# GpSimd takes 12 of 48 columns of a complex prefix product, and VectorE's next factor is copied into PSUM

**Trace summary.** The page is one execution under the profiler, slowest core; times in us unless marked ns, Lnnn a source line. Parts: engine busy times, 40 slices in busy tenths (PEclk is TensorE's granted clock), DMA queues, the critical chain, the costliest instruction groups (busy, mean ns, idle before and its releaser), DMA issues.

```text
span 607.8 us, 9995 instructions
## 1 busy us (share of the span) xinstructions
PE 511.6 (84%) x3888; PEld 498.1 (82%) x3888; DVE 387.0 (64%) x723; ACT 263.5 (43%) x520; POOL 81.2 (13%) x80
## 2 busy tenths in 40 slices
PE   0029833377999958999999999999999999999998
PEld 0029723266899946999999999999999999999997
DVE  4999999997877855889878876643134213502320
ACT  4932216296233353667766665652035014502220
POOL 2000036001000004116720020402100010010000
PEclk9999997679999976999999999999999999999999
DMA  8990000124976246677898655201000000000001
GB/s 318 351 222 5 1 0 1 45 113 171 256 170 149 53 145 224 203 242 253 262 300 276 237 189 181 79 1 52 28 2 0 14 27 0 1 27 13 2 1 39
DMA packets 63291, 70.71 MB, mean 116 GB/s; under 512 B 34976, under 2 KB 52768, under 8 KB 62736
## 3 DMA queue, kind: packets, MB, share of 16 engines
q1 hardware_dynamic: 57392, 59.87, 33.5%
q0 software_dynamic: 2880, 7.30, 4.0%
q10 hardware_dynamic: 2976, 2.96, 1.4%
HBM read 55.89 MB, written 14.22 MB: 115 GB/s over the span
## 4 chain that ended last, share of the span: by engine, by line
PE 71%; DVE 22%; DMA 4%; issue 2%; ACT 1%; SPq 0%; DVEq 0%; POOLq 0%
PE bank L1668 35%; PE pair L1758 12%; PE bank L1712 11%; PE bank L1509 2%; DVE arena L893 2%; DVE arena L991 2%; DVE arena L892 2%; DVE pair L993 2%; DVE arena L975 2%; DVE arena L933 2%; DVE arena L935 1%; PE bank L1535 1%; DVE arena L914 1%; PE bank L1554 1%; DMA arena<-in_a_im_dram 1%
## 5 line engine op out<-in xcount | busy, mean ns | idle before, releaser
L1416 DVE TENSOR_TENSOR HF<-arena,bank 128x384 f32<-128x384 f32 x48 | 26.6, 554 | 91.1 <-PE bank L1668 86.7
L1668 PE MATMUL bank<-XNT,WG 128*128 128x384 f32 x432 | 83.0, 335 | 0.0
L1668 PE MATMUL bank<-XNT,WV 128*128 128x384 f32 x432 | 82.6, 334 | 0.0
L852 ACT ACTIVATE arena<-bank 128x384 f32<-128x384 f32 x48 | 23.6, 492 | 134.7 <-PE bank L1668 134.6
L1668 PEld LDWEIGHTS bank<-XNT,WV 128*128 128x128 f32 x432 | 75.6, 188 | 0.0
L1758 PE MATMUL pair<-WO,HT 128*128 128x384 f32 x432 | 75.5, 334 | 0.0
L1668 PEld LDWEIGHTS bank<-XNT,WG 128*128 128x128 f32 x432 | 75.5, 188 | 0.0
L1758 PEld LDWEIGHTS pair<-WO,HT 128*128 128x128 f32 x432 | 74.9, 188 | 0.0
L1712 PE MATMUL bank<-W,HT 128*128 128x384 f32 (+1 forms) x384 | 69.2, 338 | 0.0
L1668 PE MATMUL bank<-XDT,W 128*128 128x240 f32 x576 | 66.7, 276 | 0.6 <-DVE HT L1330 0.6
L1440 PE MATMUL bank<-ident,arena 128*96 128x128 f32 x192 | 33.8, 357 | 39.6 <-POOL arena L478 23.9
(11 more groups left out here) (205 smaller groups left out, 842.7 us busy)
## 6 DMA issues: line engine op xcount, KB each, us to landing
S<-in_moe_w_dram SPq DMA_DIRECT2D x32, 768.0 KB, 6.3
kh_scratch<-arena SPq DMA_DIRECT2D x4, 1152.0 KB, 4.2
arena<-kh_scratch SPq DMA_DIRECT2D x6, 576.0 KB, 5.5
arena<-decay_scratch SPq DMA_DIRECT2D x14, 192.0 KB, 5.5
arena<-in_a_re_dram SPq DMA_DIRECT2D x4, 576.0 KB, 7.4
arena<-in_a_im_dram SPq DMA_DIRECT2D x4, 576.0 KB, 8.6
arena<-in_q_dram SPq DMA_DIRECT2D x4, 576.0 KB, 13.6
arena<-in_k_dram SPq DMA_DIRECT2D x4, 576.0 KB, 17.0
```

What stands on the lines that cost most here:

```text
L852: act.activation(SG[:, f % 2, :], bank[2 + f % 2][:, 0:TB], ACT.Silu)\
L1416: dve.tensor_tensor(HF[:, f % 2, :], SG[:, f % 2, :], bank[4 + f % 2][:, 0:TB], ALU.mult)\
L1668: last = pe.matmul(to, l, r, start=(n == 0), stop=(n == len(steps) - 1))
```

**Old kernel.**

| stretch, us | what | TensorE busy | VectorE busy | ScalarE busy | GpSimd busy | TensorE clock |
|---|---|---|---|---|---|---|
| 45.73 to 74.60 | first level | 27.85 | 28.39 | 7.93 | 0.00 | 1.00 |
| 74.60 to 112.47 | second level | 14.94 | 36.73 | 14.96 | 17.43 | 0.82 |
| 112.47 to 150 | k scaled, turned | 20.80 | 34.33 | 26.19 | 1.60 | 0.77 |
| 150 to 230 | scores, states, routing | 71.20 | 60.27 | 28.65 | 1.86 | 0.94 |
| 230 to 420 | experts | 188.29 | 139.54 | 113.76 | 48.28 | 0.98 |
| 420 to 607 | last layer | 184.86 | 50.80 | 44.80 | 8.91 | 1.00 |

**Task.**

```python
mag = np.sqrt(a_re * a_re + a_im * a_im)
scale = np.minimum(mag, 0.999) / (mag + 1e-06)
a_re_n, a_im_n = (a_re * scale, a_im * scale)       # (2, 8, 768, 48)
for t in range(S):
    new_re = ar * S_re - ai * S_im                  # S is 48 x 48 for each of 16 heads
    new_im = ar * S_im + ai * S_re
    S_re, S_im = (new_re + k_t v_t^T, new_im)
    y[:, :, t] = q_t^T S_re
x = moe(y)        # 1536 tokens x 384, 8 experts of width 1024, capacity 384, top 1
xn = x / sqrt(mean(x * x) + 1e-06) * rms_g
out = (silu(xn @ w_gate) * (xn @ w_val)) @ w_out    # 384 -> 1536 -> 384
```

**Patch.**

- In the first level VectorE works on columns 0 to 35 (`DV = 36`) and GpSimd on columns 36 to 47, each through the same 7 steps. GpSimd keeps its products in SBUF and starts its list of q rows afterwards; VectorE waits for GpSimd's part once, behind its own seventh step.
- For every step but the first, ScalarE copies the factor that VectorE will overwrite (`put_x`) into a PSUM buffer of two banks, one of two in turn, and VectorE reads it there. VectorE's first product goes to SBUF as before, its second one to PSUM (`pair`).
- PSUM is cut anew: two single banks and three pairs. Values are turned through bank 0 alone and scored into bank 1 alone: a group is turned only when the one before was copied out, and the first half of the scores is copied out before the second half is written.
- GpSimd and VectorE wait for q and k of a quarter through one semaphore. TensorE's matmul with zeros into bank 5 waits for the end of the first level.

```diff
--- before.py
+++ after.py
@@ -270,13 +270,19 @@
         gk = order[:, :, 2].bitcast(fp32)
         ssq, ms, rms, rr, fac = (region(51456 + n * NT, NT) for n in range(5))
 
-        bank = [ctx.enter_context(nc.psum_tensor(f"bank{i}", [P, 512], fp32)) for i in range(6)]
+        bank = [ctx.enter_context(nc.psum_tensor(f"bank{i}", [P, 512], fp32)) for i in range(2)]
+        twin = [ctx.enter_context(nc.psum_tensor(f"twin{i}", [P, 2, 512], fp32)) for i in range(2)]
         pair = ctx.enter_context(nc.psum_tensor("pair", [P, 2, 512], fp32))
-        bank += [pair[:, i, :] for i in range(2)]
+        bank += [t[:, i, :] for t in twin + [pair] for i in range(2)]
+
+        DV = 36
+        x_at = [t.rearrange("p k w -> p (k w)")[:, 0:2 * NB * DV].rearrange("p (n r d) -> p n r d", n=NB, r=2)
+                for t in (twin[0][:], twin[1][:], pair[:])]
+        by_block = A.rearrange("p (n j) r d -> p n j r d", j=JB)
 
         names = """consts_ready y_cleared v_loaded v_turned v_evac v_scored v_ready small_loaded squares_ready norm2_ready mag_ready log_done mag_inverse vec_chain
             inv_summed inv_ready
-            a_scaled prefix_prod prefix_done block_end q_scaled q_scaled_last k_half k_scaled inv_squares q_turned q_evac k_turned k_evac k_evac_late
+            a_scaled prefix_prod prefix_done block_end x_put rest_prod rest_done q_scaled q_scaled_last k_half k_scaled inv_squares q_turned q_evac k_turned k_evac k_evac_late
             ends_ready ends_stored min_ready min_turned safe_ready
             kh_stored kh_stored_last ks_turned ks_evac sc_done sc_masked sums_done statex_ready state_prod states_ready st_turned st_evac
             y_done y_evac y_turned x_evac tile_scored
@@ -292,8 +298,7 @@
             g_done v_done silu_ready hf_ready h2_high h2_ready o_done o_evac""".split()
         s = {n: sem(n) for n in names}
         a_loaded = [sem(f"a_loaded{p}") for p in range(NPC)]
-        q_loaded = [sem(f"q_loaded{p}") for p in range(NPC)]
-        k_loaded = [sem(f"k_loaded{p}") for p in range(NPC)]
+        qk_loaded = [sem(f"qk_loaded{p}") for p in range(NPC)]
         w1_loaded = [sem(f"w1_loaded{i}") for i in range(2)]
         w2_loaded = [sem(f"w2_loaded{i}") for i in range(2)]
         ks_loaded = [sem(f"ks_loaded{i}") for i in range(2)]
@@ -330,10 +335,10 @@
                 for half, src_a in ((0, a_re_c), (1, a_im_c)):
                     sp.dma_start(RAW[:, half, steps, :].rearrange("p i d -> p (i d)"),
                                  src_a[:, cols]).then_inc(a_loaded[p], 16)
-            for buf, src_a, done in ((qq, q_c, q_loaded), (kk, k_c, k_loaded)):
+            for buf, src_a in ((qq, q_c), (kk, k_c)):
                 for p in range(NPC):
                     sp.dma_start(buf[:, p * PS:(p + 1) * PS, :].rearrange("p i d -> p (i d)"),
-                                 src_a[:, p * PW:(p + 1) * PW]).then_inc(done[p], 16)
+                                 src_a[:, p * PW:(p + 1) * PW]).then_inc(qk_loaded[p], 16)
             sp.wait_ge(s["consts_ready"], 9)
             sp.dma_start(VV[:, :, 0:D], v_c).then_inc(s["v_loaded"], 16)
             for side in range(2):
@@ -471,9 +476,23 @@
                                     base=0, pattern=[[1, P]], channel_multiplier=-1))
             made(pool.iota(token_no[:], pattern=[[0, 1]], base=1, channel_multiplier=1,
                            allow_small_or_imprecise_dtypes=True))
+            pool.wait_ge(s["a_scaled"], NPC)
+            rest = [region(27648 + i * 2 * NB * (D - DV), NB, 2, D - DV) for i in range(2)]
+            for j in range(JB - 1):
+                x, y = by_block[:, :, j + 1, :, DV:D], by_block[:, :, j, :, DV:D]
+                for i in range(2):
+                    pool.tensor_tensor(rest[i], x, y[:, :, i:i + 1].broadcast_to([P, NB, 2, D - DV]), ALU.mult)\
+                        .then_inc(s["rest_prod"], 1)
+                pool.wait_ge(s["rest_prod"], 2 * j + 2)
+                pool.tensor_tensor(x[:, :, 0], rest[0][:, :, 0], rest[1][:, :, 1], ALU.subtract)\
+                    .then_inc(s["rest_done"], 1)
+                pool.tensor_tensor(x[:, :, 1], rest[0][:, :, 1], rest[1][:, :, 0], ALU.add)\
+                    .then_inc(s["rest_done"], 1)
+                pool.wait_ge(s["rest_done"], 2 * j + 2)
+
             for p in range(NPC - 1):
                 rows = slice(p * PS, (p + 1) * PS)
-                pool.wait_ge(q_loaded[p], 16)
+                pool.wait_ge(qk_loaded[p], 32)
                 pool.wait_ge(s["prefix_done"], PIECE_DONE[p])
                 pool.tensor_tensor(QH[:, rows], A[:, rows], qq[:, rows].unsqueeze(2).broadcast_to([P, PS, 2, D]),
                                    ALU.mult).then_inc(s["q_scaled"], 1)
@@ -616,17 +635,30 @@
             inverses((3,))
 
 
+            def put_x(j):
+                act.wait_ge(s["a_scaled"], NPC)
+                if j >= 3:
+                    act.wait_ge(s["prefix_prod"], 2 * j - 2)
+                act.activation(x_at[j % 2], by_block[:, :, j + 1, :, 0:DV], ACT.Copy).then_inc(s["x_put"], 1)
+
+            def side_out(side):
+                act.wait_ge(s["v_scored"], (side + 1) * NV // TG // 2)
+                act.activation(VV[:, side * NV:(side + 1) * NV, D:DW],
+                               bank[1][0:C, :].rearrange("p (n e) -> p n e", e=E), ACT.Copy).then_inc(s["v_ready"], 1)
+
             for g in range(NV // TG):
+                if g >= 2 and g % 2 == 0 and g // 2 < JB - 1:
+                    for j in ((1, 2) if g == 2 else (g // 2 + 1,)):
+                        if j < JB - 1:
+                            put_x(j)
                 act.wait_ge(s["v_turned"], g + 1)
                 if g >= 2:
                     act.wait_ge(s["v_scored"], g - 1)
-                act.activation(VT[0:D + DW, g % 2], bank[g % 2][0:D + DW, 0:TG * C].rearrange("p (j i) -> p j i", j=TG),
+                act.activation(VT[0:D + DW, g % 2], bank[0][0:D + DW, 0:TG * C].rearrange("p (j i) -> p j i", j=TG),
                                ACT.Copy).then_inc(s["v_evac"], 1)
-            act.wait_ge(s["v_scored"], NV // TG)
-            for side in range(2):
-                act.activation(VV[:, side * NV:(side + 1) * NV, D:DW],
-                               bank[2 + side][0:C, :].rearrange("p (n e) -> p n e", e=E), ACT.Copy)\
-                   .then_inc(s["v_ready"], 1)
+                if g == NV // TG // 2:
+                    side_out(0)
+            side_out(1)
 
             def inv_squares(p):
                 act.wait_ge(s["prefix_done"], PIECE_DONE[p])
@@ -926,24 +958,22 @@
 
             wide = QH.rearrange("p i r d -> p (i r d)")
 
-            def multiply(x, y, n, step, at1, at2):
-
-                t1 = wide[:, at1:at1 + 2 * n * D].rearrange("p (n r d) -> p n r d", r=2, n=n)
-                t2 = wide[:, at2:at2 + 2 * n * D].rearrange("p (n r d) -> p n r d", r=2, n=n)
-                dve.tensor_tensor(t1, x, y[:, :, 0:1].broadcast_to([P, n, 2, D]), ALU.mult)\
+            t1 = wide[:, 0:2 * NB * DV].rearrange("p (n r d) -> p n r d", r=2, n=NB)
+            t2 = x_at[2]
+            for j in range(JB - 1):
+                y, to = by_block[:, :, j, :, 0:DV], by_block[:, :, j + 1, :, 0:DV]
+                x = to if j == 0 else x_at[j % 2]
+                if j >= 1:
+                    dve.wait_ge(s["x_put"], j)
+                dve.tensor_tensor(t1, x, y[:, :, 0:1].broadcast_to([P, NB, 2, DV]), ALU.mult)\
                    .then_inc(s["prefix_prod"], 1)
-                dve.tensor_tensor(t2, x, y[:, :, 1:2].broadcast_to([P, n, 2, D]), ALU.mult)\
+                dve.tensor_tensor(t2, x, y[:, :, 1:2].broadcast_to([P, NB, 2, DV]), ALU.mult)\
                    .then_inc(s["prefix_prod"], 1)
-                dve.wait_ge(s["prefix_prod"], step * 2 + 2)
-                dve.tensor_tensor(x[:, :, 0], t1[:, :, 0], t2[:, :, 1], ALU.subtract).then_inc(s["prefix_done"], 1)
-                dve.tensor_tensor(x[:, :, 1], t1[:, :, 1], t2[:, :, 0], ALU.add).then_inc(s["prefix_done"], 1)
-                dve.wait_ge(s["prefix_done"], step * 2 + 2)
-
-            by_block = A.rearrange("p (n j) r d -> p n j r d", j=JB)
-            for j in range(JB - 1):
-                multiply(by_block[:, :, j + 1:j + 2].rearrange("p n j r d -> p (n j) r d"),
-                         by_block[:, :, j:j + 1].rearrange("p n j r d -> p (n j) r d"), NB, j,
-                         0, 2 * NB * D)
+                dve.wait_ge(s["prefix_prod"], j * 2 + 2)
+                dve.tensor_tensor(to[:, :, 0], t1[:, :, 0], t2[:, :, 1], ALU.subtract).then_inc(s["prefix_done"], 1)
+                dve.tensor_tensor(to[:, :, 1], t1[:, :, 1], t2[:, :, 0], ALU.add).then_inc(s["prefix_done"], 1)
+                dve.wait_ge(s["prefix_done"], j * 2 + 2)
+            dve.wait_ge(s["rest_done"], 2 * (JB - 1))
             def inv_sum(p):
                 dve.wait_ge(s["inv_squares"], 2 * p + 2)
```

(15 more changed lines are left out.)

**Predicted.** VectorE alone was taken to set the pace of the first level and behind it; seven steps losing 0.90 us each save 6.3 us, less 0.6 us for GpSimd's little spare, leaving 5.7 us: 603.1 us, range 601.6 to 606.6.

**After the run.** The edit saved 0.82% of the run time.

The kernel after takes 603.8 us (603.6 to 604.29, four runs) beside 608.92 us (607.93 to 609.76, four runs) before: a ratio of 0.9918, 95% interval 0.99 to 0.9935, or 5.1 us less. Its profiled execution took 604.29 us with a span of 602.5 us; before it was 609.87 and 607.8 us.

The account below looks back on a forecast made before the run.

Parts of the forecast that it names:

- VectorE's operations: First level: 1.04 ns an element and about 160 ns fixed, so 864 and 432 elements take 1.06 and 0.61 us.
- The first step, the term that was mis-sized: First level's first step: only its two products stop GpSimd, for some 2.1 us; VectorE was charged nothing.
- The sum: First level: a VectorE step of 4.12 us loses 0.90 us; seven steps save 6.3 us and end near 68.3 us.
- took 0.6 us off: First level: GpSimd's 22.4 us against VectorE's 22.5 leave little spare, so the gain was cut by 0.6 us.
- the forecast's 5.7 us: Gain from the first level after the 0.6 us deduction, expected to reach the kernel's end.
- Rows of 12 columns, the forecast's way to a slower kernel: First level: short rows make GpSimd need 4.5 us a step, VectorE waits, kernel takes 612 us; slower overall 0.06.
- seven copies fit into the gaps: First level: ScalarE's copies fit between the turned values, which end before the first q rows are scaled.
- That the gain reaches the end: Behind the first level VectorE goes on setting the pace, so the 5.7 us should reach the kernel's end.

**Why the prediction was right, and by how much its terms missed.**

The forecast was 603.1 us, range 601.6 to 606.6; measured were 603.8 us. The main cause of the gain is the one it named: VectorE alone sets the pace of the first prefix level, its operations there became a quarter shorter, and the level fell from 28.87 to 23.12 us. With VectorE on 40 columns instead of 36 and all else of the change in place, the level took 25.01 us and the kernel 606.6 us; 1.9 us of that rise is the level, and much of the rest came later in the kernel, where TensorE's granted clock was lower (0.63 for 3 us in its trace, 1.00 in that of the kernel after).

- *VectorE's operations.* Forecast: 1.06 and 0.61 us for 864 and 432 elements, worked out from two shapes of before; measured 1.06 and 0.60 us. A factor or an output in PSUM cost nothing, as forecast. The six later steps took 3.22 us each, as 4.12 - 0.90 us gives.
- *The first step, the term that was mis-sized.* The sum let VectorE pass through the first step, where its factor still lies in SBUF, in 3.22 us and charged only GpSimd for the collision. It took 3.82 us: VectorE's second product waited for a GpSimd product and took 1.66 instead of 1.06 us. So the level saved 5.75 us, not 6.3. The prediction also took 0.6 us off, but for another reason, that GpSimd would have little spare; GpSimd had 3.0 us to spare. The size agreed and the reason did not, so it is luck that the forecast's 5.7 us came so near.
- *GpSimd.* Forecast: 2.9 us a step and 2.1 us lost in the first one, 22.4 us in all; measured 2.64 us a step, 1.69 us lost, 20.1 us in all. Rows of 12 columns, the forecast's way to a slower kernel, cost nothing that can be seen: 288 elements took 0.77 us and 144 took 0.45 to 0.49 us, which is about 2 ns an element and 0.2 us fixed, against 2.2 ns in the long rows of before.
- *Why the copies into PSUM matter.* The forecast read from one pair of rows (5.07 us for a GpSimd operation alone, 6.19 us beside a VectorE operation with two SBUF inputs of 1.36 us) that such operations stop GpSimd. With ScalarE's copies left out, the two engines' products ran one after the other, the level took 29.26 us and the kernel 609.9 us, a ratio of 1.001 to the kernel before. GpSimd's help without them is worth nothing. The Trainium skill, "SBUF — State Buffer", section Terms, calls the port pair that VectorE and GpSimd share exclusive and held for the full instruction, the loser being blocked. The traces agree: 3.60 us for four products that sum to 3.66 us alone, and both engines are held up, GpSimd by 1.69 us and VectorE by 0.60 us in the first step.
- *ScalarE and TensorE.* Forecast: seven copies fit into the gaps. They are six (the first step has none), 0.90 us each, two of them waited only for VectorE to free the buffer, and none held VectorE up. The values turned through one bank ended 2.4 us later than before, with 4.7 us to spare.
- *That the gain reaches the end.* The forecast carried 5.7 us unchanged to the end, with VectorE setting the pace behind the level. VectorE is the chain of waits only until 145.6 us (139.6 us in the kernel after); from there transfers and TensorE carry most of it, and they passed the lead on: 5.97 us behind the second level, 6.11 us at the indices of the experts' rows. The kernel gained 5.3 us in the traces and 5.1 us by the medians. The rest went behind the indices, a loss that the forecast had no term for: GpSimd's first fetch of rows started 3.5 us behind them instead of 1.2 us.
- *Where the delay of the fetch comes from.* The kernel before with 28 small GpSimd operations in the place of the change's 28 had the same delay (3.4 us), and the kernel after with 16 further ones had none (1.2 us). So the count of GpSimd's instructions ahead of the fetch decides it. That what it waits for is a load of its own instructions was not seen directly; in all five traces with the delay the DMA view shows a packet of an instruction queue between 1 and 2 us behind the indices, and in the three without it none there, but the view does not name the engine. The Trainium skill, "Runtime: NRT & Kernel Launch", section Instruction fetch mechanics, says that instructions arrive in blocks of 16 KiB and that crossing a block's end is mostly hidden. If the delay is such a crossing, which no run shows, it was not hidden here: it held the fetch up by 2.3 us.
- *What the delay costs.* This isn't settled: taking it out of the kernel after saved 0.8 us of the chain of waits in each of two pairs of traces, and 1.9 us between the medians of one pair (0.7 to 3.2 us). In the three other traces with the delay it cost little or nothing, since TensorE ran at the full clock from the fetched rows to the experts' first matmul and not at half: that matmul came 10.6, 11.5 and 11.8 us behind the indices (in the kernel before with 28 small GpSimd operations, the kernel after without ScalarE's copies, and the one with 40 columns), beside 11.6 us in the kernel before, without the delay and at half clock.

**What to carry to other kernels.**

GpSimd can take a part of a VectorE chain if VectorE meanwhile has at most one input in SBUF; an engine with gaps (here ScalarE, 0.90 us a step) can put the other one into PSUM, at no price for VectorE. Split by measured speed: with 12 of 48 columns GpSimd needed 2.64 us a step and VectorE 3.22 us, so the balance lies at some two or three columns more for GpSimd (an estimate from 0.15 us a column on GpSimd and 0.075 us on VectorE in each step; not tried). A few instructions added to an engine can move a stall of some 2 us to a place far away in its list, so compare the two traces' "issue" pieces before the difference is given to the change itself.

**What the runs showed of the hardware that was not expected.**

- The exclusion of VectorE and GpSimd delays VectorE too: a product of 1.06 us took 1.66 us when GpSimd's products of 0.77 us each fell into the same stretch.
- GpSimd's first indirect fetch behind a wait of some 80 us started 3.4 or 3.5 us behind the indices in five traces of kernels with 28 more GpSimd instructions than the kernel before, and 1.2 us behind them with none more or with 44 more (28 and 16 small ones), in three traces.
- Ahead of the experts TensorE's granted clock was 0.50 or 1.00 (1.2 or 2.4 GHz) in the same short stretch: the same transposes and fill matmuls (which only keep TensorE busy) and what they wait for took 5.17 us (clock 0.50, the kernel before) or 3.58 us (clock 1.00, the kernel before with 28 small GpSimd operations). TensorE had stood for 3.1 us and run 12 fill matmuls in 2.74 us ahead of it in both kernels, and then stood for 1.1 us in the first and 1.7 us in the second. That gap alone doesn't decide it: behind one of 1.6 us the clock was 0.52 in the kernel after and 1.00 in the kernel with 40 columns. What decided the clock was not tested.
